# Three-pass products with w_out and the projections in a fused scan, mlp and attention kernel

**Profile.** The page is one execution under the profiler, slowest core; times in us unless marked ns, Lnnn a source line. Parts: engine busy times, 40 slices in busy tenths (PEclk is TensorE's granted clock), DMA queues, the critical chain, the costliest instruction groups (busy, mean ns, idle before and its releaser), DMA issues.

```text
span 784.8 us, 13046 instructions
## 1 busy us (share of the span) xinstructions
PE 679.6 (87%) x5208; PEld 508.0 (65%) x5208; DVE 549.5 (70%) x1091; ACT 408.6 (52%) x743; POOL 0.2 (0%) x4
## 2 busy tenths in 40 slices
PE   0026626899999999999999999999999999999998
PEld 0025525776756788876666788776566888766665
DVE  4999794899967568799787476998685465430431
ACT  7503055733757864534767774446576225343564
POOL 0000000000000000000000000000000000000000
PEclk9999667999999999999999999999999999999999
DMA  8494535410028844500059555100186240000001
GB/s 336 171 221 139 122 110 94 161 41 0 1 81 203 219 104 75 192 0 1 0 141 249 157 110 169 46 1 1 40 202 163 61 85 1 1 0 1 1 22 41
DMA packets 95837, 73.83 MB, mean 94 GB/s; under 512 B 10913, under 2 KB 87969, under 8 KB 95137
## 3 DMA queue, kind: packets, MB, share of 16 engines
q1 hardware_dynamic: 95776, 73.01, 34.2%
HBM read 49.34 MB, written 23.65 MB: 93 GB/s over the span
## 4 chain that ended last, share of the span: by engine, by line
PE 59%; DVE 27%; DMA 5%; ACT 4%; issue 3%; SPq 1%; DVEq 0%; ACTq 0%
PE wide L1426 7%; PE wide L1407 6%; PE wide L1303 5%; PE bank L1477 5%; PE wide L1378 5%; DVE cv L1038 5%; PE wide L1461 4%; PE wide L1368 4%; PE bank L1495 4%; DVE m L867 3%; PE wide L1315 3%; PE wide L1402 3%; DVE m L866 2%; DVE heads L1042 2%; PE bank L1378 2%
## 5 line engine op out<-in xcount | busy, mean ns | idle before, releaser
L1078 DVE TENSOR_REDUCE nmax<-wide 128x1 f32<-128x768 f32 (+2 forms) x96 | 55.3, 617 | 80.7 <-PE wide L1435 80.7
L1368 PE MATMUL wide<-x_hi_lo,win_hi 128*128 128x384 f32 x384 | 109.0, 354 | 1.9 <-DVE x_hi_lo L1000 1.9
L1378 PE MATMUL wide<-heads,wout 128*128 128x384 f32 x256 | 88.3, 488 | 1.8 <-DVE heads L1042 1.8
L1303 PE MATMUL wide<-heads 96*128 96x128 f32 x384 | 55.6, 305 | 24.1 <-DMA heads<-heads_dram 23.9
L1038 DVE SCALAR_TENSOR_TENSOR cv<-h,wconv,cv 128x768 f32<-128x768 f32 x64 | 64.8, 1013 | 14.9 <-ACT cv L611 13.1
L1368 PEld LDWEIGHTS wide<-x_hi_lo,win_hi 128*128 128x128 f32 x384 | 69.9, 188 | 6.5 <-issue 3.8
L606 ACT ACTIVATE h<-wide 128x384 f32<-128x384 f32 x64 | 31.4, 492 | 81.2 <-PE wide L1368 64.1
L1303 PEld LDWEIGHTS wide<-heads 96*128 96x128 f32 x384 | 51.5, 215 | 28.6 <-DMA heads<-heads_dram 24.7
L1378 PEld LDWEIGHTS wide<-heads,wout 128*128 128x128 f32 x256 | 47.7, 190 | 31.1 <-DVE heads L1042 5.1
L1426 PE MATMUL wide<-attn 64*128 64x512 f32 (+3 forms) x256 | 65.0, 482 | 2.3 <-ACT attn L634 2.3
L658 ACT ACTIVATE xs<-wide 128x896 f32<-128x896 f32 x48 | 44.1, 918 | 43.7 <-PE wide L1461 43.5
(11 more groups left out here) (141 smaller groups left out, 1340.3 us busy)
## 6 DMA issues: line engine op xcount, KB each, us to landing
heads<-heads_dram SPq DMA_DIRECT2D x96, 192.0 KB, 4.3
araw<-a_in SPq DMA_DIRECT2D x12, 768.0 KB, 6.1
araw<-qk_in SPq DMA_DIRECT2D x12, 768.0 KB, 6.5
heads_dram<-m SPq DMA_DIRECT2D x24, 384.0 KB, 4.2
heads_dram<-araw SPq DMA_DIRECT2D x24, 384.0 KB, 4.5
v<-v_in SPq DMA_DIRECT2D x4, 1536.0 KB, 6.6
out_dram<-h SPq DMA_DIRECT2D x24, 192.0 KB, 3.5
wout<-w_out_t SPq DMA_DIRECT2D x1, 1536.0 KB, 11.9
```

The lines of the kernel that those rows point to most:

```text
L1078: dve.tensor_reduce(nmax[:, t, side:side + 1], slot_scores(t, side), AXX, ALU.max, negate=True).then_inc(s_nm, 1)
L1303: last = MM(low[2 + quad][:, hh * P:(hh + 1) * P], k_of(c, hd), q_of(c, hd), start=True, stop=True)
L1368: last = MM(low[u % 2][:, 0:NT], w[:, k, mt * P:(mt + 1) * P], xs[:, k, n * NT:(n + 1) * NT], start=(k == 0 and part == 0), stop=(k == KT ...
L1378: last = MM(mlp_bank[u][:, 0:NT], wout[:, mt, k * P:(k + 1) * P], hgate(mt)[:, n * NT:(n + 1) * NT], start=(mt == 0), stop=(mt == MT - 1))
```

**Old kernel.**

| what | before |
|---|---|
| median of 3 runs (lowest to highest) | 788.14 us (787.99 to 788.83) |
| the profiled execution, time / span | 786.61 us / 784.8 us |
| busy PE (matmul) / PEld (weight load) | 679.6 us, 87% / 508.0 us, 65% |
| busy DVE / ACT / POOL | 549.5 us, 70% / 408.6 us, 52% / 0.2 us |
| chain that ended last, by engine | PE 59%, DVE 27%, DMA 5%, ACT 4%, issue 3% |
| L1038 DVE taps, 128x768, x64 | 64.8 us busy, 1013 ns each |
| L1042 DVE gate, 128x768, x32 | 30.5 us busy, 954 ns each |
| L1368 PE x @ w_in, passes x384 and x192 | 109.0 and 64.6 us busy |
| L1378 PE product with w_out, records x256 and x128 | 88.3 and 46.5 us busy |
| TensorE's granted clock, whole run | 0.976 |

**Computes.**

```python
# scan, per token t
S_re, S_im = ar * S_re - ai * S_im + k v^T, ar * S_im + ai * S_re
y[t] = q[t] @ S_re
# mlp: 384 -> 1024 -> 384
h = np.maximum(x @ w_in, 0.0)
conv_out = sum(conv_w[k] * shifted(h, k) for k in range(3))     # along the tokens
x = (h * sigmoid(conv_out)) @ w_out
# experts e = 0..3, head size 64
logits = x @ w_gate
q, k, v = x @ wq[e], x @ wk[e], x @ wv[e]
a = softmax(causal(scale * q @ k.T))
out += weight_of_top2(logits, e) * (a @ v @ wo[e])
```

**Patch.** The high parts (rounded float32) of w_out and of the projection weights are formed by ScalarE. The low part of w_out is formed once by GpSimd, stored in DRAM, and loaded in two halves into the space of `attn` at each mlp; those of the projection weights are formed by VectorE in batch 0's mlp. The gated tile and the mlp's result are split likewise: ScalarE writes the high part, VectorE the low part; the last tile is gated and split by VectorE in two halves. Each product of w_out and of v, q, k becomes three passes. The cumulative steps of batches 1 and 2 are spread differently over the tiles, one norm and weight write of theirs stand before the mlp, and some of the next batch's preparation shifts by a slot.

```diff
+CUM_AT = [0, 1, 2, 3, 5, 7, 9, 10, 10]
+FIRST_CUM_AT = [0, 0, 0, 2, 4, 6, 8, 10, 10]
...
             def first_tap(b, mt):
                 act.wait_ge(s_hr, NN * (MT * b + mt) + NN)
+                if mt >= 2:
+                    act.wait_ge(s_hl, (MT - 1) * b + mt - 1)
...
+            def gated_high(b, mt):
+                act.wait_ge(s_hg, (MT - 1) * b + mt + 1)
+                nc.scalar.activation(hgate(mt, 0), cv[:, mt % 2, :], ACT.Copy).then_inc(s_hh, 1)
...
+            def weights_high(n):
+                w, raw = split[n]
+                if n == 0:
+                    act.wait_ge(s_raw, 48)
+                nc.scalar.activation(w[:, 0], raw, ACT.Copy).then_inc(s_wh, 1)
...
             def gate_h(b, mt):
                 dve.wait_ge(s_sg, MT * b + mt + 1)
-                TT(hgate(mt), h[:, mt % 2, 1:S + 1], cv[:, mt % 2, :], ALU.mult).then_inc(s_hg, 1)
+                TT(cv[:, mt % 2, :], h[:, mt % 2, 1:S + 1], cv[:, mt % 2, :], ALU.mult).then_inc(s_hg, 1)
+            def gated_low(b, mt):
+                dve.wait_ge(s_hh, (MT - 1) * b + mt + 1)
+                TT(hgate(mt, 1), cv[:, mt % 2, :], hgate(mt, 0), ALU.subtract).then_inc(s_hl, 1)
+            def last_gate(b):
+                mt = MT - 1
+                dve.wait_ge(s_sg, MT * b + mt + 1)
+                for n in range(NN):
+                    own = slice(n * NT, (n + 1) * NT)
+                    hb, cb = h[:, mt % 2, 1 + n * NT:1 + (n + 1) * NT], cv[:, mt % 2, own]
+                    TT(hgate(mt, 0)[:, own], hb, cb, ALU.mult).then_inc(s_lh, 1)
+                    TT(cb, hb, cb, ALU.mult).then_inc(s_lh, 1)
+                    dve.wait_ge(s_lh, 2 * NN * b + 2 * n + 2)
+                    TT(hgate(mt, 1)[:, own], cb, hgate(mt, 0)[:, own], ALU.subtract).then_inc(s_ll, 1)
+            def weights_low(n):
+                w, raw = split[n]
+                dve.wait_ge(s_wh, n + 1)
+                TT(w[:, 1], raw, w[:, 0], ALU.subtract).then_inc(s_wl, 1)
+            def mlp_low(b):
+                for u in range(KT * NN):
+                    n, k = u // KT, u % KT
+                    own = slice(n * NT, (n + 1) * NT)
+                    dve.wait_ge(s_be, KT * NN * b + u + 1)
+                    TT(xT_lo[:, k, own], mlp_bank[u][:, 0:NT], xT_hi[:, k, own], ALU.subtract).then_inc(s_bl, 1)
...
+                if b and more:
+                    write_w(b + 1, UNITS - 1)
                 x_low(b, NC - 1)
...
                 for mt in range(MT):
-                    k0, k1 = CUM_AT[mt], CUM_AT[mt + 1]
+                    at = CUM_AT if b else FIRST_CUM_AT
+                    k0, k1 = at[mt], at[mt + 1]
...
+                    if mt >= 1:
+                        gated_low(b, mt - 1)
...
-                    if more and mt == 1:
+                    if b == 0 and mt == 1:
                         norm(b + 1, UNITS - 1)
                         write_w(b + 1, UNITS - 1)
-                gate_h(b, MT - 1)
+                    if b == 0 and 4 <= mt < 7:
+                        weights_low(mt - 4)
+                last_gate(b)
                 if more:
-                    cum(b + 1, 0, UNITS, HEAD, HEAD + 2)
+                    cum_products(b + 1, 0, UNITS, HEAD)
+                mlp_low(b)
+                if more:
+                    cum_combine(b + 1, 0, UNITS, HEAD)
+                    cum(b + 1, 0, UNITS, HEAD + 1, HEAD + 2)
                     w_sumsq(b + 1, 0)
                     cum(b + 1, 0, UNITS, HEAD + 2, HEAD + 3)
                     w_sumsq(b + 1, 1)
-                if more:
                     inverse(b + 1, 0)
-                    w_sumsq(b + 1, 2)
-                    scale_qk(b + 1, 0)
                 for side in range(2):
                     row_max(b, 0, side)
+                if more:
+                    w_sumsq(b + 1, 2)
                 expert_gates(b)
                 if more:
+                    scale_qk(b + 1, 0)
                     inverse(b + 1, 1)
-                    qk_product(b + 1, 0, 1, 1)
                 for side in range(2):
                     row_max(b, 1, side)
-                if more:
-                    qk_product(b + 1, 0, 1, 0)
...
+        @block.gpsimd
+        def _(pool):
+            for mt in range(MT):
...
+                pool.tensor_tensor(first_low[:, o:o + DM], raw_out[:, own], wout[:].rearrange("p m n -> p (m n)")[:, own],
+                                   ALU.subtract).then_inc(s_ol, 1)
+            pool.wait_ge(s_ol, MT)
+            pool.dma_start(low_dram, first_low).then_inc(s_os2, 16)
...
             def mlp_products(b, mt):
-                pe.wait_ge(s_hg, MT * b + mt + 1)
-                for u in range(KT * NN):
+                if mt < MT - 1:
+                    pe.wait_ge(s_hl, (MT - 1) * b + mt + 1)
+                if mt % (MT // 2) == 0:
+                    pe.wait_ge(s_lo[mt // (MT // 2)], 16 * b + 16)
+                def product(u, part):
                     n, k = u // KT, u % KT
...
+                    w = low_tile(mt) if part == 1 else wout[:, mt, :]
+                    return MM(mlp_bank[u][:, 0:NT], w[:, k * P:(k + 1) * P],
+                              hgate(mt, part // 2)[:, n * NT:(n + 1) * NT],
+                              start=(mt == part == 0), stop=(mt == MT - 1 and part == 2))
...
             def project(b, u):
...
                 if u == 0:
-                    pe.wait_ge(s_wc, 64)
-                    pe.wait_ge(s_be, KT * NN * b + KT)
+                    pe.wait_ge(s_wl, 3)
+                    pe.wait_ge(s_bl, KT * NN * b + KT)
...
+                for k in range(KT):
+                    for part, (x, r) in enumerate(((xT_hi, 0), (xT_hi, 1), (xT_lo, 0))):
+                        edge = {"start": k == part == 0, "stop": (k, part) == (KT - 1, 2)}
```

More of the change, by code:

```diff
@@ L83, with program @@
 PROBT = 4
+RING = 4
+HALF_OUT = MT // 2 * DM
 SCALE = 1.0 / float(np.sqrt(HD))
-def program(nc, a_in, qk_in, v_in, w_in, conv_w, w_out, w_q, w_k, w_vg, w_o, consts, out, g_dram, qk_dram):
+def program(nc, a_in, qk_in, v_in, w_in, conv_w, w_out, w_q, w_k, w_vg, w_o, consts, out, g_dram, qk_dram, low_dram):
     with ExitStack() as ctx:
@@ L106, in program @@
         wconv = sb("wconv", [P, MT, 3])
[L107 to L110, removed]
+        wout = sb("w_out_hi", [P, MT, DM], F32R)
+        wq = sb("wq_hi_lo", [P, 2, KT, E * HD], F32R)
+        wk = sb("wk_hi_lo", [P, 2, KT, E * HD], F32R)
+        wvg = sb("wvg_hi_lo", [P, 2, KT, E * HD + E], F32R)
         wo = sb("wo", [P, E // 2, DM])
@@ L121, in program @@
         st = sb("st", [2 * D, 2, H, HS])
+        with nc.sbuf_tensor("mlp_hi_lo", [P, 2 * RING * S], F32R) as mlp_parts:
+            xT_hi, xT_lo = (mlp_parts[:, r * KT * S:(r + 1) * KT * S].rearrange("p (k s) -> p k s", k=KT)
+                            for r in range(2))
+            first_low = mlp_parts[:, H * 2 * CH * SLOTS_A - MT * DM:]
         heads = sb("heads", [P, SLOTS_A * 2 * H * CH])
@@ L132, in program @@
         cv = sb("cv", [P, 2, S])
+        with nc.sbuf_tensor("w_out_lo", [P, 2 * E // 2 * S + NC * E * HD], F32R) as out_low:
+            wout_lo = out_low[:, out_low.shape[1] - MT * DM:]
         attn = sb("attn", [P, 2 * E // 2 * S + NC * E * HD])
@@ L171, in program, with hgate, low_tile @@
         mask_parts = attn[:, attn.shape[1] - 4 * P:]
+        split, o = [], 0
+        for w in (wq, wk, wvg):
+            n = KT * w.shape[3]
+            split.append((w, v[:].rearrange("p c h n -> p (c h n)")[:, o:o + n].rearrange("p (k n) -> p k n", k=KT)))
+            o += n
+        assert o <= NC * H * HS
         wide_weights = stage[:, 0:2 * E * HD]
-        xT = heads[:, 0:KT * S].rearrange("p (k s) -> p k s", k=KT)
         probT = xs[:, 2 * SHORT:2 * SHORT + PROBT * KEYS].rearrange("p (b s) -> p b s", b=PROBT)
         assert 2 * SHORT + PROBT * KEYS <= xs.shape[1]
-        def hgate(mt):
-            return heads[:, mt * S:(mt + 1) * S]
+        raw_out = xs[:, 0:MT * DM]
+        def hgate(mt, part):
+            o = (2 * (mt % RING) + part) * S
+            return mlp_parts[:, o:o + S]
+        def low_tile(mt):
+            o = (MT - 1 - mt) * DM
+            return wout_lo[:, o:o + DM]
         wide = [ctx.enter_context(nc.psum_tensor(f"wide{i}", [P, 1024], F32)) for i in (0, 1, 2)]
@@ L233, in program @@
         s_w = sem("weights_loaded")
-        s_wc = sem("weights_c_loaded")
+        s_wc = sem("w_o_loaded")
+        s_raw = sem("projection_weights_loaded")
+        s_wh = sem("projection_weights_hi_ready")
+        s_wl = sem("projection_weights_lo_ready")
         s_a = [sem(f"gates_loaded_unit{u}") for u in range(UNITS)]
@@ L277, in program @@
         s_hg = sem("h_gated")
+        s_hh = sem("h_gated_hi_copied")
+        s_hl = sem("h_gated_lo_ready")
+        s_lh = sem("last_tile_gated")
+        s_ll = sem("last_tile_lo_ready")
+        s_or = sem("w_out_loaded")
+        s_oh = sem("w_out_hi_ready")
+        s_ol = sem("w_out_lo_ready")
+        s_os2 = sem("w_out_lo_stored")
```

(132 more changed lines are left out.)

19 lines of the change are left out of this document (11 added, 8 removed).

**Predicted.** The prediction took TensorE to set the pace of batch 3's mlp, with VectorE nearly as busy in batches 0 to 2. Batch 0 +3, batches 1 and 2 -6, batch 3 -8, scans and store +2: about -9, so 780 us, range 771 to 789.

**Outcome.** Slower: a run takes 7.1% more time than it did.

The change makes the kernel slower: 848.13 us (median of 4, 840.63 to 858.66) against 788.07 us, a ratio of 1.0709 with a 95% interval of 1.0664 to 1.0755. The profiled execution is the slowest of the four (858.66 us, span 856.8 us, granted clock 0.924 where the others had 0.937 to 0.941), so its stage lengths add up to about 10 us more than those of a median execution.

A forecast was written before the change was run, and what follows sets the result against it.

The forecast's parts named there:

- The step that failed: Mlps of batches 1 and 2: last gate about 4 us later, projections start about where they did, shorter projections give 3 us each.
- 3 us net: Batch 0's mlp: nothing moves away, three low parts of weights come too, 11 us more for VectorE, some 3 us net loss.
- The price of the work: VectorE in the mlps of batches 0 to 2: seven low parts of gated tiles, about 0.95 us each.
- The step on the scans and the last store: Scans, and the last store of q and k a slot later: may cost 2 to 3 us together.
- the price of three passes: TensorE: three passes make 0.52 us per w_out product for 0.645, 3.12 us a tile; projections 4 us less per batch.
- the 6 us of batch 3's mlp: Batch 3's mlp: TensorE sets the pace, so w_out products save 0.75 us a tile, 6 us over eight tiles.
- The rival named in the prediction: Batches 0 to 2: VectorE's extra 12 us per batch paid in full, about 793 us; slower by over 0.2% had chance 0.20.

**Why the prediction was wrong.**

It forecast 780 us, 8 us faster, with a range of 771 to 789; the kernel takes 848.13 us, 60 us slower.

**Main cause: where the low part stands in VectorE's order.** The products of a gated tile with w_out now need its low part, and VectorE forms that at the end of its turn, behind the second tap and the next batch's cumulative steps, where the gate that released these products before stood at the head. At every second tile TensorE and VectorE so take turns instead of overlapping: TensorE waits 41.3 us in all for low parts (1.8 us for the gate before), and after such a wait its clock can be at the lower level (18 passes in 6.13 us behind a wait of 5.26 us, 3.16 us in the last batch). With the low part formed right behind the first tap, and nothing else changed, the kernel took 815.7 us, 32.4 us less, and mlps 1 and 2 went from 75 to 64.5 and 66 us; the four mlps give 23 us of it. The old kernel with only its wait moved to the end of VectorE's turn took 813.2 us against 789.14, and its mlps give 23 us of that too.

**The step that failed.** The prediction said that in batches 1 and 2 the last gate comes about 4 us later and the projections start about where they did. It added up VectorE's operations and compared the sum with the stage, as if a busy time of 42 of 46 us meant that VectorE runs through. That is a sum of work; it didn't ask, for each wait that the change adds, at which point of the other engine's order the release stands. The mlps of batches 1 and 2 grew by 18 us each. In batch 0, where it said 3 us net, the mlp alone grew by 12.1.

**The price of the work was about right, where work is what counts.** A kernel that leaves out the seven low parts of an mlp has mlps 0 to 2 some 6.5 us shorter than one that forms them early (7 x 0.95 us had been put down), and takes 801.48 us against 815.7. In mlp 0 that is more than half of the loss: VectorE was busy for 63.6 of its 70.8 us, and moving the low part there gained only 1.1 us.

**The step on the scans and the last store, 2 to 3 us for both, was mis-sized.** The change put the decay's store and load ahead of the last store of q and k on SyncE, whose waits stop all that is behind them. With the old order of these two lines back, alone, the kernel took 833.86 us, 14.3 us less, and both stretches from the projections to the next mlp were as short as before (111.4 and 112.4 us, against 123.3 and 126.2 in the profiled execution of the kernel after). In that execution only 3.5 us of the first stretch was delay; the scan behind it ran at a granted clock of 0.78 and took 41.85 us instead of 33.39, which three other runs with the same order did not repeat in that size (35 to 40 us).

**The clock was left out.** The prediction took every pass at 173 ns. TensorE, made to wait, lost its clock: its busy time in batch 1's mlp was 59.6 us at a granted clock of 0.89, against 51.6 us at 1.00 for the same passes in batch 3. Padding the waits of mlps 0 to 2 with useless products took the kernel from 848.13 to 832.07 us, of which 9.3 us lie in these mlps; why the rest fell is open. The Trainium skill, page "TensorE: Matmul & The Clock Gate", section "HAM oscillation — how this bites in real kernels", tells of a kernel whose bursts of matmuls start slow after each wait for DMA. The 6.13 us behind the 5.26 us wait agree; here the wait is for another engine.

**What was right: the price of three passes.** In batch 3 a tile of w_out took 3.16 us where 3.12 was forecast, and attention 3 with its projections fell from 78.0 to 73.9 us, 4 us as forecast. But the 6 us of batch 3's mlp didn't come (56.6 to 56.5 us): TensorE saves 3.1 us between its first w_out product and the last of w_in (31.9 us against 35.0), and loses that at both ends. Its first product with w_out comes 2.3 us later (10.3 us after the start of the first nine w_in passes against 8.0), and from the last w_in product to the first projection it takes 12.1 us against 11.6, where three shorter tiles should have saved 2 us, since sigmoid, gate, taps and low part now stand in line there.

**The rival named in the prediction,** that VectorE's 12 us per batch are paid in full, for 793 us, had the right side and the lesser cause. With the low part early and the old order of the store, both, the kernel takes 809.79 us. What is left of the loss, 21.7 us, is probably for the most part that: mlps 0 to 2 are still 10.5, 7.3 and 8.7 us longer than before, of which the low parts are about 6.5 us each, going by the kernel that leaves them out. That kernel kept SyncE's changed order; leaving out the low parts with the old order was not tried.

**What to carry to other kernels.**

Before adding an operation to a chain between two engines, look up where it stands in the issuing engine's order: a release at the end of a turn can make the engines take turns even where neither is full (TensorE and VectorE were each busy for some 59 of 75.3 us), and moving one operation was worth 32 us here. Read the idle rows of both engines together, before and after: when both waits grow (TensorE's for the low part from 1.8 us for the gate to 41.3, VectorE's for the sigmoid from 26.2 to 37.7), the order is to be mended first, and only then is it worth counting work. And work taken from TensorE is worth its time only where nothing makes it wait: in batch 1's mlp the passes at full clock would have been 5.0 us less busy time than before, and the lower clock added 8.0 us.

**What was not expected of the hardware.**

A wait can cost TensorE more than itself, and the price varies. Behind a wait of 4.49 us the rest of a scan took 41.85 us at a granted clock of 0.78; behind 4.44 us, in the run with the low part early, it took 36.00 us at 0.92; with the store first, behind 0.82 us, 33.39 us at 1.00, with the same instructions.

GpSimd slows VectorE. While GpSimd formed the low part of w_out (8 subtractions in 11.68 us, from 30.56 us on), VectorE's operations on two SBUF tensors took nearly twice their time. GpSimd's line in the kernel after, then three of VectorE's, the first nearly free of GpSimd and two beside it:

```profile
30.56 11.68 POOL L1394 TENSOR_TENSOR mlp_hi_lo<-xs,w_out_hi 128x384 fp32r<-128x384 f32 x8 [30.12 <-ACT w_out_hi L666]
29.92 0.76 DVE L940 TENSOR_TENSOR m<-W 128x588 f32<-128x588 f32 x1
30.71 1.47 DVE L952 TENSOR_TENSOR W<-m 128x588 f32<-128x588 f32 x1
32.21 1.44 DVE L954 TENSOR_TENSOR m<-W 128x588 f32<-128x588 f32 x1
```

The same two in the kernel before:

```profile
30.75 0.77 DVE L884 TENSOR_TENSOR W<-m 128x588 f32<-128x588 f32 x1
31.56 0.77 DVE L886 TENSOR_TENSOR m<-W 128x588 f32<-128x588 f32 x1
```

When GpSimd was done, VectorE was 5.2 us behind the kernel before (one and the same operation began at 42.67 us and at 37.47). The first mlp began 4 to 12 us later in all runs with this part; how much of that is GpSimd's was not tried. The Trainium skill, page "SBUF — State Buffer", section "Who interferes with whom", states that a VectorE instruction with two SBUF inputs contends with a GpSimd instruction that reads SBUF. The 0.77 us that became 1.47 agree.
